# Attention, experts and a normalised layer in one kernel: four score banks at the start, the last tile in halves, statistics in another order

### What does this kernel compute?

```python
def _attn_ref(q, k, v, n_global, n_local):          # 2 x 8 heads, 768 positions, depth 64
    scores = scale * np.matmul(q, k.transpose(0, 1, 3, 2))
    keep = is_global | is_local                     # 8 global keys, 96 local ones
    scores = scores - slopes * dist                 # a distance bias for each head
    scores = np.where(keep, scores, -1e9)
    a = softmax(scores)
    return np.matmul(a, v)

def _moe_ref(x, domain_probs, w1, w2):              # 1536 tokens, 512 wide, 4 experts of 1024
    for e in range(E):
        out += p[:, e:e + 1] * (np.maximum(x @ w1[e], 0.0) @ w2[e])

def _moe2_ref(x, w_in, w_out, g_ln):
    h = x @ w_in                                    # 512 -> 1024
    solu = h * softmax(h)
    ln = (solu - mu) / np.sqrt(var + 1e-06) * g_ln
    return ln @ w_out                               # 1024 -> 512
```

### What does the change do?

The first block's scores for the second query tile (`e` = 1) go to the two banks of `o_ps`, so that each of the block's four products has its own bank, and VectorE's wait is for the one product that its tile needs. The idle transposes write to `pT_ps[1]` instead of `o_ps`. There are nine warm-up products instead of ten. ScalarE's second bias is computed ahead of its branch. In the last layer the second tile's `moments` and `affine` each stand one place earlier in VectorE's order. The last tile's products with `w_out` are made for the left 256 columns, then for the right, into two banks, and each half is copied and stored by itself.

```diff
-WARM_UP = 10
+WARM_UP = 9
...
+        def last_out(part):
+
+            return xr_ps[:, 0:DM // 2] if part else out_ps[1][:, 0:DM // 2]
...
-        def score_bank(j, b, m):
-
+        def score_bank(j, b, m, e):
+
+            if isinstance(j, int) and j == 0 and b == 0 and e:
+                return o_ps[:, m, :]
             if isinstance(j, int) and j == 0 and b == 1:
                 return xt_ps[:, 512 * m:512 * m + 512]
             return s_ps[m][:, :]
...
-            for s in range(TT):
+            for s in range(TT - 1):
                 sp.wait_ge(out_copied, s + 1)
                 sp.dma_start(out[s * P:(s + 1) * P, :], o_sb[:, s % 2, :]).then_inc(out_stored[s % 2], 16)
-            for m in range(2):
-                sp.wait_ge(out_stored[m], 16 * DUOS)
+            for part in range(2):
+                cols = slice(part * DM // 2, (part + 1) * DM // 2)
+                sp.wait_ge(out_copied, TT + part)
+                sp.dma_start(out[(TT - 1) * P:, cols], o_sb[:, 1, cols]).then_inc(out_stored[1], 16)
+            sp.wait_ge(out_stored[0], 16 * DUOS)
+            sp.wait_ge(out_stored[1], 16 * DUOS + 16)
...
             def keep_up(n):
 
                 for _ in range(n):
-                    nc.tensor.transpose(o_ps[:, 1, 0:P], ident[:, :], ident[:, :])
+                    nc.tensor.transpose(pT_ps[1][:, 0:P], ident[:, :], ident[:, :])
...
+            def last_down(part):
+
+                s = TT - 1
+                if part == 0:
+                    pe.wait_ge(ln_split, s + 1)
+                    at_least(pe, out_copied, s - 1)
+                cols = slice(part * DM // 2, (part + 1) * DM // 2)
+                for c in range(FC):
+                    nc.tensor.matmul(last_out(part), ln_hi[1][:, c, :], wout_hi(c)[:, cols], start=(c == 0), stop=False)
+                    nc.tensor.matmul(last_out(part), ln_hi[1][:, c, :], wout_lo(c)[:, cols], start=False, stop=False)
+                    mm = nc.tensor.matmul(last_out(part), ln_lo[1][:, c, :], wout_hi(c)[:, cols], start=False,
+                                          stop=(c == FC - 1))
+                mm.then_inc(out_ready, 1)
...
-            down(TT - 1, 0, 1)
+            last_down(0)
+            last_down(1)
...
             nc.scalar.activation(counts[:, 8:9], minus_half[:, :], ACT.Exp).then_inc(exp_loaded, 1)
+            second_bias()
             with act.If(is_short(act)):
-                second_bias()
                 attend()
...
-            copy_out(TT - 1)
+            act.wait_ge(out_stored[1], 16 * (DUOS - 1))
+            for part in range(2):
+                act.wait_ge(out_ready, TT + part)
+                nc.scalar.activation(o_sb[:, 1, part * DM // 2:(part + 1) * DM // 2], last_out(part), ACT.Copy
+                                     ).then_inc(out_copied, 1)
...
-                dve.wait_ge(scored, START + UL * j + 4 * b + 3 + m)
+                first = isinstance(j, int) and j == 0 and b == 0
+                dve.wait_ge(scored, START + 1 + 2 * e + m if first else START + UL * j + 4 * b + 3 + m)
...
                 left_moments(1)
+                moments(1)
                 ln_lo_part(0)
-                moments(1)
+                affine(1)
                 add_up(LAST, 4, 1, E - 1)
-                affine(1)
                 fourth_up(1)
```

More of the change, by code:

```diff
@@ L881, in scores @@
                         keys = qk[b][rows, :].rearrange("p (n c) -> p n c", c=P)[:, 2 + e:5 + e:2, :]
-                    nc.tensor.matmul(score_bank(j, b, m)[:, 2 * e * P + (0 if i else P):2 * (e + 1) * P],
+                    nc.tensor.matmul(score_bank(j, b, m, e)[:, 2 * e * P + (0 if i else P):2 * (e + 1) * P],
                                      qk[b][rows, e * P:(e + 1) * P], keys, start=True, stop=True).then_inc(scored, 1)
@@ L1579, in add_bias @@
                 if i:
-                    s, c, o = score_bank(j, b, m)[:, at:at + 2 * P], c[:, 0:2 * P], neg_s[:, t % (2 * STEP_TILES), :]
+                    s, c, o = score_bank(j, b, m, e)[:, at:at + 2 * P], c[:, 0:2 * P], neg_s[:, t % (2 * STEP_TILES), :]
                 else:
-                    s, c, o = score_bank(j, b, m)[:, at + P:at + 2 * P], c[:, 2 * P:], neg_s[:, t % (2 * STEP_TILES), P:]
+                    s, c, o = score_bank(j, b, m, e)[:, at + P:at + 2 * P], c[:, 2 * P:], neg_s[:, t % (2 * STEP_TILES), P:]
                 dve.sem_inc(waited, 1)
```

### What did one profiled run look like?

One profiled execution on the slowest core, in us unless ns is written; L12 is line 12 of the kernel. 1 busy time (PEld: TensorE's weight loads), 2 busy tenths in 40 slices (PEclk: granted clock), 3 DMA queues, 4 the chain that ended last, 5 costly groups with the idle time before them and its releaser, 6 DMA issues.

```text
span 745.5 us, 12507 instructions
## 1 busy us (share of the span) xinstructions
PE 740.5 (99%) x3972; PEld 650.6 (87%) x3972; DVE 514.9 (69%) x1031; ACT 224.2 (30%) x421; POOL 348.5 (47%) x335
## 2 busy tenths in 40 slices
PE   9999999999999999999999999999999999999998
PEld 8888899889898998988988898989898887888886
DVE  5777777676666766767666676676669858767772
ACT  5767741111111111111111111111115475433322
POOL 5358446153542535425263352643519986442400
PEclk9999999999999999999999999999999999999999
DMA  9735300100101000011000100000030200000001
GB/s 258 204 106 148 106 30 1 57 29 29 39 18 56 28 28 28 28 56 28 28 28 28 56 26 31 28 28 0 0 114 18 96 0 15 15 29 28 20 25 42
DMA packets 38082, 36.11 MB, mean 48 GB/s; under 512 B 14496, under 2 KB 30880, under 8 KB 38048
## 3 DMA queue, kind: packets, MB, share of 16 engines
q1 hardware_dynamic: 36448, 33.59, 14.8%
q10 hardware_dynamic: 1600, 2.10, 0.8%
HBM read 32.54 MB, written 3.15 MB: 48 GB/s over the span
## 4 chain that ended last, share of the span: by engine, by line
PE 96%; DVE 2%; ACT 1%; issue 1%; POOL 0%; DVEq 0%; POOLq 0%
PE y_ps L864 35%; PE p_ps L844 31%; PE o_ps L911 5%; PE s_ps L882 3%; PE pT_ps L892 3%; PE up_ps L1090 3%; PE up_ps L1089 3%; PE up_ps L1091 3%; PE out_ps L1119 2%; PE out_ps L1121 2%; PE out_ps L1120 2%; PE lnT_ps L1104 1%; PE xt_ps L922 1%; PE xr_ps L1013 1%; PE o_ps L989 1%
## 5 line engine op out<-in xcount | busy, mean ns | idle before, releaser
L864 PE MATMUL y_ps<-w2s,hs 128*128 128x512 f32 x1140 | 286.0, 395 | 0.1
L844 PE MATMUL p_ps<-xs,ws 128*128 128x384 f32 x1344 | 255.1, 336 | 0.0
L864 PEld LDWEIGHTS y_ps<-w2s,hs 128*128 128x128 f32 x1140 | 212.3, 188 | 41.0 <-DVE acc L1565 0.7
L844 PEld LDWEIGHTS p_ps<-xs,ws 128*128 128x128 f32 x1344 | 237.5, 188 | 11.0
L1565 DVE SCALAR_TENSOR_TENSOR acc<-y_ps,pr,acc 128x512 f32<-128x512 f32 x178 | 133.0, 748 | 79.8 <-PE y_ps L864 79.0
L1183 ACT ACTIVATE hs<-hs_sum 128x384 fp32r<-128x384 f32 x128 | 67.3, 526 | 352.4 <-DVE hs_sum L1530 233.4
L1549 DVE SCALAR_TENSOR_TENSOR hs<-hs_sum,hs 128x384 fp32r<-128x384 f32 x128 | 97.0, 767 | 4.3 <-ACT hs L1183 2.3
L625 POOL TENSOR_TENSOR ws_sum<-raw_sum 128x256 f32<-128x256 f32 x16 | 11.8, 737 | 146.3 <-PE p_ps L844 146.0
L656 POOL CAST w2s<-raw_sum 128x1024 fp32r<-128x1024 f32 x16 | 16.9, 1055 | 86.3 <-PE y_ps L864 86.3
L1196 ACT ACTIVATE neg_s<-neg_s,row 128x256 f32<-128x256 f32 (+1 forms) x96 | 42.0, 482 | 24.2 <-DVE row L1584 24.1
L1584 DVE CUSTOM_DVE_ANT_0 neg_s<-s_ps,bias 128x256 f32<-128x256 f32 (+1 forms) x92 | 32.9, 398 | 18.4 <-PE s_ps L882 16.4
(11 more groups left out here) (163 smaller groups left out, 965.8 us busy)
## 6 DMA issues: line engine op xcount, KB each, us to landing
raw_sum<-in_w SPq DMA_DIRECT2D x28, 512.0 KB, 3.5
qk<-in_qkW SPq DMA_DIRECT2D x32, 128.0 KB, 3.7
qk<-in_qkW SPq DMA_DIRECT2D x16, 256.0 KB, 3.7
v_sb<-in_v SPq DMA_DIRECT2D x16, 192.0 KB, 3.1
out<-o_sb SPq DMA_DIRECT2D x12, 256.0 KB, 2.0
raw_sum<-in_w ACTq DMA_DIRECT2D x4, 512.0 KB, 7.6
raw_sum<-in_w_in SPq DMA_DIRECT2D x1, 2048.0 KB, 7.8
wout_lo_a_sum<-in_w_out SPq DMA_DIRECT2D x1, 1792.0 KB, 7.6
```

Of the source, the lines that this page charges most:

```text
L844: mm = nc.tensor.matmul(bank, ws[slot][:, w, part, kk, :], xs[:, 2 * bt + kk, x, part, :], start=(kk == 0 and w == 1 and x == 1), stop=(kk ...
L864: mm = nc.tensor.matmul(mixed_at(s, t), hs[ring][:, h, b, tok], w2s[slot][:, w, f, :], start=(f == 0 and h == 1 and w == 1), stop=(f == 1 ...
```

### How fast was the old version?

| | before |
|---|---|
| median of three runs | 747.38 us |
| profiled execution, its own time | 747.51 us |
| its span | 745.5 us |
| TensorE busy | 740.5 us, 99% |
| VectorE busy | 514.9 us, 69% |
| GpSimd busy | 348.5 us, 47% |
| ScalarE busy | 224.2 us, 30% |
| granted clock of TensorE, mean | 1.0 |
| the last tile's 24 products with `w_out` | 736.63 to 742.38 us, one each 0.23 us |
| end of the last copy to end of the span | 743.01 to 745.5 us |
| the usual step from a product's start to the first transpose behind it | 0.24 us (725.90 to 726.14) |
| the step before the second tile's transposes | 0.80 us (625.77 to 626.57) |
| a ScalarE copy of 128 x 256 elements | 0.36 us |

### Faster or slower?

The kernel needs nearly the same time, 0.16% less.

| | before | after |
|---|---|---|
| median | 747.35 us (746.92 to 748.04, 22 runs) | 746.15 us (745.6 to 747.57, 22 runs) |
| ratio | | 0.9984, 95% interval 0.9978 to 0.999 |
| profiled execution, its own time | 747.51 us | 746.02 us |
| its span | 745.5 us | 744.1 us |

The change gains 1.2 us, 0.16%. The prediction had said 746.0 us, range 745.2 to 746.9.

What follows compares the result with a forecast made beforehand. The prediction took TensorE, busy for 99% of the span, to bound the kernel almost everywhere. Its gains of 0.7 (start), 0.56 (statistics) and 0.1 us (end) summed to 1.4 us, giving 746.0 us, range 745.2 to 746.9.

Steps and rivals of the forecast that it cites:

- The start: First block's scores: one less warm-up product (0.46 us) and four banks (0.28) move the chain to TensorE by about 0.7 us.
- The statistics moved ahead: Last layer's beginning: statistics fill VectorE's 1.12 us hole, and TensorE's whole 0.56 us stall for the second tile goes.
- TensorE behind it has no slack: At the first transposes: the chain's gain of about 0.7 us passes on to TensorE in full.
- The end: Last tile in halves: products lose 0.4 us, copy shrinks from 0.60 to about 0.36, store gives 0.3; net 0.1 gained.
- The named way to a slower kernel: Last tile: 256-column products bound by weight loads at 0.19 us, 3.5 us more, 749.1 us; chance of slower 0.06.

Runs made afterwards that it cites:

- the start alone: Kernel before with nine warm-up products, four banks with a wait per product for the first block's scores, second bias ahead of ScalarE's branch: 747.0 us, ratio 0.9996.
- a further edit of the last layer: Kernel after with the eleventh tile's ln_lo ahead of the last tile's aggregation of statistics in VectorE's order: 745.85 us, ratio to before 0.998.
- the statistics alone: Kernel before with only the second tile's statistics moved one place earlier in VectorE's order: 746.94 us, ratio 0.9995.
- the end alone: Kernel before with only the last tile's products, copy and store in halves: 747.07 us, ratio 0.9997.

### Why was the prediction right?

The forecast was 1.4 us of gain, and the measurement 1.2 (747.35 to 746.15 us, ratio 0.9984, interval 0.9978 to 0.999); the profiled execution's span fell by 1.4. The main cause of the outcome is that TensorE, busy for 99% of the span, lost a wait of 0.58 us for the second tile of the last layer, and that the tail behind its last product got 0.41 us shorter, net of slower products. The start adds the rest: 0.15 us by what these leave of the 1.2 (with 0.05 that the statistics gained further on), 0.35 by the kernel with the start alone. With each of the three parts alone the kernel took 746.94 (statistics), 747.07 (end) and 747.0 us (start), gains of 0.41, 0.28 and 0.35 us, sum 1.04. Each such difference is smaller than its interval of about 0.7 us, so the sizes rest on the traces, where the first two repeat within about 0.02 us from kernel to kernel and the start does not. That the total came out so close is partly luck: the start was put too high by 0.35 us or more, the end too low by 0.3.

- **The statistics moved ahead (forecast 0.56 us): right.** The reasoning was that VectorE idled 1.12 us in front of a correction while the second tile's statistics stood behind it, and that TensorE later waited for that tile. In the trace after, the hole is filled and the step between the first two tiles' transposes fell from 7.03 to 6.45 us, 0.58 gained; it is 7.03 in every trace without this edit and 6.45 or 6.46 in every trace with it. The correction it was moved ahead of began at 621.33 instead of 621.68 and held up nobody.

- **The start (forecast 0.7 us): right as far as ScalarE, too large for TensorE.** The forecast added 0.46 us for a tenth warm-up product, if the first block's queries have landed, and 0.28 for a bank of its own for each product, and let the chain from VectorE through ScalarE to the transposes move by the sum. It did: the first block's scores began 0.42 us sooner, which is what the product measured, and ScalarE's third result came at 7.83 instead of 8.54 us, 0.71 sooner. The step that failed is the last one, that "TensorE behind it has no slack". Ahead of those transposes TensorE computes the second block's scores, and these waited for keys that landed at 6.43 us. At the third block's scores 0.53 us was left of the gain, at the fourth's 0.34, and that much stayed to the last layer in this pair of traces. In six traces, among them one with the start of the kernel before, the fourth block's scores began 6.03 us behind the landing of those keys, and never sooner; the trace of before was only 0.45 us above that floor. So a load that no wait in the trace of before had shown caps the start. Taking yet another warm-up product away, in a kernel that a further edit of the last layer had brought to 745.85 us, gave 745.75, no gain to speak of. What one edit of the start is worth stays open: with the tenth warm-up product put back the kernel took 746.4 us, with the first block's scores in two banks again 746.39, with the second bias behind ScalarE's branch again 746.32, none of them told from 746.15 beyond the noise.

- **The end (forecast 0.1 us net): too small.** The 48 half-width products were put at 0.125 us each, 0.4 us lost; they took 0.119, and the step to the last copy grew by only 0.11. The copy gave 0.22 (0.24 forecast) and the store, whose estimate from half the bytes was 0.3, gave 0.30. The net is 0.41 in the traces, 0.28 by the medians of the run with this edit alone.

- **The named way to a slower kernel did not come.** It was that half-width products would be bound by their weight loads at the 0.19 us that each is recorded with. There is a floor, but it is not there: with the last tile in four parts, 96 products of 128 columns, weight loads followed each other every 0.11 us, and the kernel took 751.13 us, 5.0 more. The row that had shown it beforehand was the one after a wait, where the second load began 0.10 us after the first. The Trainium skill, "TensorE: Matmul & The Clock Gate", section "LDWEIGHTS (loading the stationary operand)", gives a load's time as its columns divided by 1.2 per nanosecond, an estimate of 107 ns for 128; the measured step of 111 ns agrees.

### What carries over to other kernels?

When one of several things that end together is made shorter, look for the next one before adding its full length to a sum: in this program's first microseconds it was a load, and it can be found by asking when each load was issued and landed, even where no wait on it shows yet. Where two profiles differ by a few tenths of a microsecond, compare the same step in all the traces at hand: the steps of the last layer repeated within about 0.02 us, the start moved by 0.8. In an engine that runs in program order, a hole in front of an instruction is the place for short work that another engine waits for later. Splitting a last tile shortens the tail behind it as long as a piece's products take longer than the step of the weight loads (0.119 against 0.11 us here): two pieces gained 0.3 to 0.4 us here, four lost 5.0 against them.

### What did the runs show of the hardware that was not expected?

**The slow first stretch of TensorE is not of a fixed length.** Ten warm-up products, 20 passes, took 4.63 us in the trace of before, 4.64 in two others, and 3.87 in the run with the statistics alone, whose start is the same code. With eight, 16 passes took 3.55. From one pass to the next it is 0.213 us in the slow stretch and 0.11 us behind it. With the statistics alone the short steps began at 3.91 us; in the traces of before and of the end alone the steps were still long at 6.1 us; with the second block's keys issued by ScalarE they were long until past 9 us. The profile's granted clock reads 1.00 in every stretch from zero, so only the steps show this. With it the landmark at the third block's scores moved between 8.72 and 9.64 us among traces with the old start. The Trainium skill, "TensorE: Matmul & The Clock Gate", section "What you observe", says that the change from slow to fast steps comes up to 500 ns earlier or later from run to run; here it moved by over 2 us between executions of the same start, more than the page allows, and the measurement decides.

**Loads issued sooner, on another engine, pushed back those that were needed first.** With the second block's keys issued by ScalarE from 0.74 us on, the first block's own landed at 6.56 us instead of 4.25, and the kernel lost 2.3 us. At 3 to 7 us the memory engines' share was already 0.8 to 1.1 in the trace of before.
